# Block sums and roundings' rests moved to VectorE in longer rows, and three changes that go with it

**Profiler page.** One profiled execution on the slowest core, in us unless ns is written; L12 is line 12 of the kernel. 1 busy time (PEld: TensorE's weight loads), 2 busy tenths in 40 slices (PEclk: granted clock), 3 DMA queues, 4 the chain that ended last, 5 costly groups with the idle time before them and its releaser, 6 DMA issues.

```text
span 1954.7 us, 22250 instructions
## 1 busy us (share of the span) xinstructions
PE 1762.9 (90%) x8024; PEld 1485.1 (76%) x8024; DVE 1318.0 (67%) x1694; ACT 763.7 (39%) x1240; POOL 720.6 (37%) x373
## 2 busy tenths in 40 slices
PE   7998989899989999999999989999998798979887
PEld 6776767777777788878888877798897576868676
DVE  6747465655556421588898469878866877787776
ACT  4424242333334211454445344444444343434342
POOL 5532313132332340345556423414402626253443
PEclk9999999999999999999999989999998898989898
DMA  7746465756556546634432843243268333342521
GB/s 191 204 140 193 147 200 150 201 172 189 173 170 201 180 152 226 246 144 153 142 104 98 343 157 128 107 157 113 109 257 354 105 103 96 96 114 74 146 53 29
DMA packets 314829, 308.70 MB, mean 158 GB/s; under 512 B 142432, under 2 KB 277088, under 8 KB 311904
## 3 DMA queue, kind: packets, MB, share of 16 engines
q1 hardware_dynamic: 314720, 307.29, 48.4%
HBM read 172.49 MB, written 134.74 MB: 157 GB/s over the span
## 4 chain that ended last, share of the span: by engine, by line
PE 43%; DVE 20%; issue 3%; DMA 2%; ACT 1%; SPq 0%; ACTq 0%; DVEq 0%
PE psum L931 15%; PE psum L932 14%; PE psum L933 14%; DVE g_lo L1457 10%; DVE h_lo L1457 6%; DVE g_rows L1534 2%; DVE g_rows L1532 1%; DMA hidden_T<-g_rows 1%; DMA layer_out_T<-y_low 1%; DVE g_parts L1520 1%; ACT g_hi L1201 0%; PE psum L954 0%; DVE y_top L1470 0%; DVE kv_hi L1399 0%; ACT h_hi L1201 0%
## 5 line engine op out<-in xcount | busy, mean ns | idle before, releaser
L1457 DVE TENSOR_TENSOR g_lo<-g_raw,g_hi 128x448 fp32r<-128x448 f32 (+1 forms) x280 | 313.4, 1150 | 59.7 <-ACT g_hi L1201 59.5
L931 PE MATMUL psum<-x_hi,weights 128*128 128x512 f32 x864 | 346.3, 401 | 4.3 <-DVE x_lo L1426 3.8
L933 PE MATMUL psum<-x_lo,weights 128*128 128x512 f32 x864 | 339.4, 393 | 0.0
L932 PE MATMUL psum<-x_hi,weights 128*128 128x512 f32 x864 | 339.0, 392 | 0.0
L931 PE MATMUL psum<-g_hi,g_w 128*128 128x448 f32 (+1 forms) x560 | 230.1, 411 | 71.9 <-DVE g_lo L1457 71.9
L1445 DVE TENSOR_TENSOR hid<-psum,act_out 128x512 f32<-128x512 f32 x108 | 74.6, 691 | 286.9 <-PE psum L933 214.8
L1457 DVE TENSOR_TENSOR h_lo<-h_raw,h_hi 128x448 fp32r<-128x448 f32 (+1 forms) x210 | 230.4, 1148 | 19.6 <-ACT h_hi L1201 19.5
L1201 ACT ACTIVATE g_hi<-g_raw 128x448 fp32r<-128x448 f32 (+1 forms) x280 | 164.3, 590 | 181.3 <-PE psum L933 170.2
L931 PE MATMUL psum<-y_hi,w_in_f 128*128 128x448 f32 (+1 forms) x560 | 210.7, 376 | 23.5 <-ACT g_parts L1260 23.5
L932 PE MATMUL psum<-g_hi,g_w 128*128 128x448 f32 (+1 forms) x560 | 221.3, 395 | 0.0
L933 PE MATMUL psum<-g_lo,g_w 128*128 128x448 f32 (+1 forms) x560 | 220.2, 393 | 0.0
(11 more groups left out here) (113 smaller groups left out, 3071.5 us busy)
## 6 DMA issues: line engine op xcount, KB each, us to landing
hidden_T<-hid SPq DMA_DIRECT2D x108, 256.0 KB, 3.4
forms_w_out<-fact_forms SPq DMA_DIRECT2D x28, 896.0 KB, 6.2
hidden_T<-g_rows SPq DMA_DIRECT2D x48, 448.0 KB, 2.7
g_raw<-hidden_T SPq DMA_DIRECT2D x12, 1792.0 KB, 7.5
h_raw<-hidden_T SPq DMA_DIRECT2D x12, 1344.0 KB, 6.4
hidden_T<-g_rows SPq DMA_DIRECT2D x32, 480.0 KB, 3.0
g_raw<-hidden_T SPq DMA_DIRECT2D x8, 1920.0 KB, 8.3
forms_w_in<-fact_forms SPq DMA_DIRECT2D x32, 448.0 KB, 5.4
```

What stands on the lines that cost most here:

```text
L931: pe.matmul(acc, w_hi, xh, start=start, stop=False, skip_group_check=goes_on)
L932: pe.matmul(acc, w_lo, xh, start=False, stop=False, skip_group_check=goes_on)
L933: return pe.matmul(acc, w_hi, xl, start=False, stop=stop, skip_group_check=goes_on)
L1457: dve.tensor_tensor(of.lo[t % of.ring][:, 0:n], of.block(of.slot_of(p, i), n)[:, kt, :], of.hi[t % of.ring][:, 0:n].bitcast(F32), ALU.subt ...
```

**Starting point.**

| | us |
|---|---|
| median of 3 runs | 1957.36 (1955.87 to 1962.51) |
| profiled execution | 1956.46, its span 1954.7 |
| TensorE busy | 1762.9 (90%), mean granted clock 0.962 |
| VectorE busy | 1318.0 (67%) |
| ScalarE busy | 763.7 (39%) |
| POOL busy | 720.6 (37%) |

**Task.**

```python
# attention, 8 heads of 64: softmax of q over the head dimension, of k over the tokens
q_s = softmax(q, axis=-1); k_s = softmax(k, axis=2)
x   = q_s @ (k_s^T @ v)                    # -> [4608, 512]
# layer 1: w_gate, w_val [512, 1536], w_out [1536, 512]
h1  = silu(x @ w_gate) * (x @ w_val)
y   = h1 @ w_out
# layer 2: w_in [512, 2048], w_out2 [2048, 512]
h2  = elu(y @ w_in)                        # where(h > 0, h, exp(min(h, 0)) - 1)
out = h2 @ w_out2
```

**Modification.**

1. **Sums and rests.** POOL keeps only the four sums of a weight unit. In A the seven forms of a unit are rounded by ScalarE in one row of 1792 elements six slots after the load, and VectorE takes the rests in rows of 1024 and 768, seven and nine slots after it; the store moves to ten slots after the load, and the units move by one slot (first in chunk 1, last in chunk 8). In P, C and D all block sums and rests of y are VectorE's. Rows are longer: in P roundings and rests take pieces of three k-tiles (1344 or 1440 elements), in D of two (896 or 960); sums take half a block (three or four k-tiles). The rings hold four pieces, as many tiles as before. A sum stands in VectorE's stream right behind the rests of the half before it is needed; `lead` tells how many half forms the rests run ahead of the products (2 in P, 1 in D). y has seven buffers instead of five, so no sum is in place over a block that is still read (except one).
2. **Contraction halves.** In P and D a form runs half 0 for dp 0 and dp 1, then half 1 for dp 0 and dp 1. Forms 0, 4, 5, 6 of pair p use banks 2 (p mod 2) + dp. U6 (after form 4) and U7 (after form 5) are copied by ScalarE; C12 and C22 are added later, and form 3 is left in its bank until C12 is added.
3. **ELU.** For the top half of the features (f = 0) ScalarE computes r = Relu(-h) and exp(-r), and VectorE needs one operation, max(e - 1, h). The other half is as before.
4. SP's order in P and D follows the new times: blocks are loaded in the order r11, r12, r21, r22, and the lower results of a pair are stored in the next.

The core of the diff:

```diff
-        b_ring_at = run_of(PAIRS_AT, 2 * NB, 9) + run_of(FACT_AT, 2 * NB, 3)
+        SUB_B, SUB_D = KT1 // 2, KT2 // 4
+        b_ring_at = run_of(PAIRS_AT, 2 * NB * SUB_B, 3) + [FACT_AT]
...
             def done(self, p, i, dp):
-                return (p * 7 + i) * (self.kt + 1) + (self.kt + 1 if dp else 1)
-            def free_for(self, engine, p, i, kt):
-                t = self.seq(p, i, kt) - self.ring
+                return (p * 7 + i) * (self.pieces + 1) + (self.pieces + 1 if dp else self.in_half + 1)
+            def free_for(self, engine, p, i, s):
+                t = self.seq(p, i, s) - self.ring
                 if t >= 0:
-                    engine.wait_ge(self.p_done, t // self.kt * (self.kt + 1) + t % self.kt + 2)
-            def source_ready(self, engine, p, i, kt):
+                    f, s = divmod(t, self.pieces)
+                    engine.wait_ge(self.p_done, f * (self.pieces + 1) + s + (1 if s < self.in_half else 2))
...
-        unit_slots = [(0, 30)] + [(n, s) for n in range(1, 8) for s in (3, 15, 27)]
+        unit_slots = [(n, s) for n in range(1, 8) for s in (2, 14, 26)] + [(8, 2)]
         unit_at = dict(zip(unit_slots, range(len(units))))
         assert len(unit_at) == len(units)
+        UNIT_HI, UNIT_LO, UNIT_OUT = 6, (7, 9), 10
+        UNIT_LO_FORMS = (slice(0, 4), slice(4, 7))
...
-            def down(of, bank, p, i, dp):
+            def down(of, bank, p, i, dp, half):
                 _, n = pairs_of_tokens[p]
                 w = of.w[i]
-                for kt in range(of.kt):
-                    t = of.seq(p, i, kt)
+                for s in range(half * of.in_half, (half + 1) * of.in_half):
+                    t = of.seq(p, i, s)
                     if dp == 0:
                         pe.wait_ge(of.lo_made, t + 1)
-                    r = t % of.ring
-                    mm = product(psum[:, bank, 0:n], [w[:, half, kt, dp * P:(dp + 1) * P] for half in range(2)],
-                                 (of.hi[r][:, 0:n], of.lo[r][:, 0:n]),
-                                 kt == 0 and i in (0, 1, 2), kt == of.kt - 1, i > 2)
-                    if dp == 1 or kt == of.kt - 1:
+                    for k in range(of.piece):
+                        kt = s * of.piece + k
+                        mm = product(psum[:, bank, 0:n], [w[:, part, kt, dp * P:(dp + 1) * P] for part in range(2)],
+                                     [of.split(x, t)[:, k * n:(k + 1) * n] for x in (of.hi, of.lo)],
+                                     kt == 0 and i in (0, 1, 2), kt == of.kt - 1, i > 2)
+                    if dp == 1 or s == of.pieces - 1:
...
+                        for half in range(2):
+                            for dp in range(2):
+                                u = 2 * p + dp
+                                bank = (2 * (p % 2), 4, 6, 6, 2 * (p % 2), 2 * (p % 2), 2 * (p % 2))[i] + dp
+                                if half == 0:
+                                    if i == 0 and p < 2:
+                                        pe.wait_ge(*before[0][2 * p + dp])
+                                    elif i == 0 and of is stage_b:
+                                        pe.wait_ge(of.c21_out, u - 3)
+                                    elif i == 0:
+                                        pe.wait_ge(o_turned_made, turned(p - 2, 21, dp))
+                                    elif i in (1, 2) and p == 0:
+                                        pe.wait_ge(*before[i][dp])
+                                    elif i in (1, 2):
+                                        pe.wait_ge((of.c11_made, of.c12_made)[i - 1], u - 1)
+                                    else:
+                                        pe.wait_ge((of.p5_copied, of.p1_copied, of.u6_copied, of.u7_copied)[i - 3], u + 1)
+                                down(of, bank, p, i, dp, half)
...
+            def round_unit(u):
+                act.wait_ge(fact_summed, 4 * (u + 1))
+                if u:
+                    act.wait_ge(fact_stored, stores_of(u) * 16)
+                act.activation(fact_forms[:, 0, :, :], fact_raw[:, 0:7, :], ACT.Copy).then_inc(fact_hi_made, 1)
...
+            def round_half(of, at):
+                for p, i, s in of.pieces_of_half(at):
+                    t = of.seq(p, i, s)
+                    of.source_ready(act, p, i, s)
+                    of.free_for(act, p, i, s)
+                    if of is stage_b and t == of.ring - 1:
+                        act.wait_ge(fact_stored, stores_of(len(units)) * 16)
+                    act.activation(of.split(of.hi, t), of.rows_of(p, i, s), ACT.Copy).then_inc(of.hi_made, 1)
...
+            def down_stage(of, copy):
+                for p in range(NP):
+                    for i in range(7):
+                        if i in (3, 5, 6):
+                            copy(p, {3: "p5", 5: "u6", 6: "u7"}[i], 1)
+                        round_half(of, (p * 7 + i) * 2 + of.lead)
+                        if i == 2:
+                            copy(p, "p1", 0)
+                            copy(p, "p1", 1)
+                        if of is stage_b and p == NP - 1 and i == 6:
+                            first_y((0, 1))
+                        round_half(of, (p * 7 + i) * 2 + 1 + of.lead)
+                        if i in (2, 4, 5):
+                            copy(p, {2: "p5", 4: "u6", 5: "u7"}[i], 0)
+                        if of is stage_b and i == 0 and p:
+                            copy(p - 1, "c21", 0)
+                            copy(p - 1, "c21", 1)
+                        if of is stage_b and p == NP - 1 and i == 6:
+                            first_y((2, 3))
+                            copy(p, "c21", 0)
+                            copy(p, "c21", 1)
+                            first_y((4, 5, 6))
...
-                act.activation(c_e[x][f][:, side * n:side * n + n], of, ACT.Exp).then_inc(made, 1)
+                e = c_e[x][f][:, side * n:side * n + n]
+                if f:
+                    act.activation(e, of, ACT.Exp).then_inc(made, 1)
+                else:
+                    act.activation(e, of, ACT.Relu, scale=-1.0).then_inc(r_made, 1)
+                    act.wait_ge(r_made, u * 4 + 2 * side + x + 1)
+                    act.activation(e, e, ACT.Exp, scale=-1.0).then_inc(made, 1)
...
+            def rest_of_half(of, at):
+                for p, i, s in of.pieces_of_half(at):
+                    t = of.seq(p, i, s)
+                    dve.wait_ge(of.hi_made, t + 1)
+                    dve.tensor_tensor(of.split(of.lo, t), of.rows_of(p, i, s), of.split(of.hi, t).bitcast(F32),
+                                      ALU.subtract).then_inc(of.lo_made, 1)
+            def sum_blocks(of, p, which, half):
+                slots = of.slots(p)
+                r11, r21, r12, r22 = [of.half_of(slot, p, half) for slot in slots]
+                if which == 0:
+                    dve.wait_ge(of.raw_landed[slots[0]], 16 * (p + 1))
+                    dve.wait_ge(of.raw_landed[slots[2]], 16 * (p + 1))
+                    dve.tensor_tensor(r12, r12, r11, ALU.subtract).then_inc(of.t_made, 1)
+                    return
+                replaced = (3, 0, 1)[which - 1]
+                dve.wait_ge(of.lo_made, of.seq(p, replaced, (half + 1) * of.in_half - 1) + 1)
+                dve.wait_ge(of.t_made, of.sums(p, min(which - 1, 1), half))
+                if which == 1:
+                    dve.tensor_tensor(r22, r22, r12, ALU.subtract).then_inc(of.t_made, 1)
+                elif which == 2:
+                    dve.tensor_tensor(r11, r22, r11, ALU.subtract).then_inc(of.t_made, 1)
+                else:
+                    dve.tensor_tensor(r21, r21, r22, ALU.subtract).then_inc(of.t_made, 1)
...
+            def down_stage(of, results):
+                sums_at = {0: (0, 0), 1: (0, 1)}
+                for which in range(1, 4):
+                    for half in range(2):
+                        sums_at[5 + 2 * which + half - of.lead] = (which, half)
+                for p in range(NP):
+                    for i in range(7):
+                        for half in range(2):
+                            rest_of_half(of, (p * 7 + i) * 2 + half + of.lead)
+                            if i * 2 + half in sums_at:
+                                sum_blocks(of, p, *sums_at[i * 2 + half])
+                            if of is stage_b and p == NP - 1:
+                                if (i, half) == (5, 1):
+                                    sum_y(0, 0)
+                                    sum_y(0, 1)
+                                elif i == 6 and half == 1:
+                                    rest_of_y(0, 0)
+                            results(p, i, half)
+                            if of is stage_b and p == NP - 1 and i == 6:
+                                sum_y(0, 2 + half)
...
+                if f:
+                    dve.tensor_scalar(e, e, 1.0, 1.0, ALU.min, ALU.subtract).then_inc(m_made, 1)
```

(5 more changed lines are left out.)

605 lines of the change are left out of this document (293 added, 312 removed).

**Estimate beforehand.** D was taken as bound by VectorE and POOL excluding each other on SBUF. Savings 5 (layer 1) + 5.4 (P) + 15.6 (C) + 107.3 (D) = 133.3 us: span 1954.7 to 1821.4, + 1.8 + 0.9 = 1824; range 1803 to 1862.

**After the run.** The kernel now needs 8.3% less time.

The changed kernel takes 1796.8 us (median, 1794.7 to 1799.0), the kernel before 1959.8 (1955.9 to 1962.5): ratio 0.917, 95% interval 0.915 to 0.919. I had said 1824, range 1803 to 1862. The profiled execution has a span of 1793.9 us; against the 1821.4 that I had worked out for it, it is 27.5 us short.

What follows compares the result with a forecast made beforehand.

Steps and rivals of the forecast that it cites:

- The bound, and D: Stage D: VectorE and POOL exclude each other, 83 us per 448 pair against TensorE's 67.7; the change saves 107.3 us.
- Layer 1: the step that failed: Layer 1: less waiting for k_max and x_lo against new waits, between -16 and +8 us, taken as -5.
- The clock's allowance: Time left for the clock: 5 us in P (clock and starts), 8 in C and 8 in D.
- TensorE's own pace: Matmuls at 0.2157 us (480 tokens) and 0.2015 (448): 261.0 us for P, 348.1 each for C and D.
- The loop of 4.6 us a round: P, forms 4 to 6: VectorE and ScalarE take 4.6 us against TensorE's 3.63; stalls of 3.7 us per pair, 18.5 in P.
- rival 1: P and D: each handover costs 0.35 instead of 0.05 us, twice per round; 1860 us, chance 0.13.
- the second group's stop: C: ScalarE's wait for the store of g_rows stays behind earlier loads, shortened by 4 us; 7.0 us with the Relu.
- The boundaries' 0.7 us each: C: waits at the four boundaries between pairs shrink from 13.1 us to 0.7 each, 2.8 in all.
- D's order: D: the sum of r12 ahead of form 1's rest stalls 4.9 us at the start; later stalls 1.3 per pair.
- The tail: After D's last matmul: 4.5 us, the same as before.
- Rival 3: VectorE's long rows run at POOL's rate, 2.43 us for 896, slowing P and D; about 2200 us, chance 0.03.
- The clamp: C: half the clamp on ScalarE, 80 fewer VectorE operations (0.39 us each), 80 more Relus of 0.58.

**Why the prediction was right or wrong.**

**The bound, and D.** Right. POOL's hold on VectorE was the largest part of D's bound: block sums on POOL alone bring 66 us of D's 114 back, and the waits there are for held rests. VectorE's rates came out at 1.09, 1.56 and 2.02 us for the forecast 1.09, 1.56 and 2.03. By the Trainium skill (VectorE: DVE Perf Modes, errata) the estimates were 1.56 and 2.02; the trace agrees. But I had credited D to one cause; the halves and the banks are worth 35 and 34 us each when they alone are undone. The three add up to 136, more than 114, so they overlap: what one gives hangs on the others being in place. No run undoes two at once.

**Layer 1: the step that failed.** "Between -16 and +8, I take -5" against a measured 23, with 21 to 24 in the three kernels that isolate it. The mechanism was right and the gain for k_max and x_lo about so: the runs show 9 and 4 us for my "at most 12" and 3.8. Two terms failed. I gave layer 1 nothing for the clock, without a reason: the earlier trace rows had 0.99 there and I read that as full, but it was four falls of 3.4 us, 14 us at 1.2 GHz, of which some 7 are lost. And I set 8 us against the gain for rests ahead of h's product and k_max; no wait for h shows in any of these traces, and k_max's are 0.65 us in the mean with the rests there. Then I took 5 from the middle of the bounds. 9, 4 and 7 are 20 of the 23 us; the other 3 lie in no row. So even my bound of 16 was too small; with 23 in place of 5 the forecast would have been 1806.

**The clock's allowance: mis-sized.** I had left 5, 8 and 8 us in P, C and D, 21 in all. The trace after has one fall of 10.2 us in C and one of 6.8 in D, both begun within a stop; the slow matmuls behind them cost 2.6 and 1.6 us from start to start, and the ten stops of 0.9 to 1.4 us in P set off none. Against this I had TensorE's own pace too fast: 0.2157 and 0.2015 us from the earlier trace rows make 348.1, but D without a wait takes 353.5, P 262.3 instead of 261.0. Counting the matmuls of a short stretch takes in those that its edges cut: in the stretches of the earlier trace rows they are 0.2172 and 0.2027 us apart from start to start. Over whole stages after the change, without slow ones, it is 0.217 (480 tokens) and 0.203 (448) in P, 0.218 and 0.204 in C, 0.218 and 0.205 in D. The two errors partly cancel in C and D.

**P.** The loop of 4.6 us a round (4.4 in the trace), two late copies in each pair: right in kind, 3.7 us of stall forecast, 2.9 measured (276.9 less 262.3, over five pairs). The stage came out 8 us below the forecast: 4 from the stalls and 5 from the clock's allowance, less 1 for TensorE's pace. The slower handover of rival 1 did not come. What I did not ask is whether the row's length makes the loop; it does, and shorter rows remove it.

**C.** 7.0 forecast for the second group's stop and 10.5 measured; I had taken 4 off for a queue that had drained further, and it had not. The boundaries' 0.7 us each did not come. That the sum is right to 1 us is luck: TensorE's pace took some 4 us more than I had, the stop 3.5 more, the clock 5 less and the boundaries 2.8 less.

**D's order.** Start 4.9 forecast, 5.9 measured; the 1.3 per pair did not come.

**The tail.** I had it unchanged. It took 10.2 us instead of 4.5:

```profile
1782.60 9.55 SPq L674 DMA_DIRECT2D out_dram<-o_turned  x18
...
1785.16 0.65 DVE L1520 STREAM_TRANSPOSE o_turned<-psum 128x448 f32<-128x448 f32 x1 [1.46 <-DMA out_dram<-o_turned]
1787.23 0.65 DVE L1520 STREAM_TRANSPOSE o_turned<-psum 128x448 f32<-128x448 f32 x1 [1.42 <-DMA out_dram<-o_turned]
```

With c22 moved next to the end, six of the last pair's eight results are turned and stored in the last 15 us, over three buffers. I had looked at the new order on VectorE and not at the stores that it bunches.

**Rival 3** leaned on "half of VectorE's rests in before show 2.5 us". In the trace before 74 of the 280 g_lo take over 2 us, about a quarter. It did not come: 1.09 us for 896.

**The clamp.** Right: nothing. The Trainium skill (ScalarE: Activation LUTs, Rules for kernel authors) would give relu to VectorE; with either placement the time is the same here.

**What to carry to other kernels.**

A long two-operand elementwise instruction on POOL held VectorE's two-operand ones up to its own length here, whoever had time to spare in the mean; look for VectorE instructions with a minimum and a maximum far apart, and before moving the work, try cutting POOL's instruction (in layer 1 that gave as much). A clock of 0.99 in a long stage was several falls, and each stood at a stop that could be removed: price the stop and its fall together. Where two engines hand the same rows to and fro, the row's length is part of the latency of every handover: shorter rows with more instructions can win on an engine that is not the bound. Where two dependent steps of a side chain stand next to each other in TensorE's order, the wait between them is bare; a shift by one slot that puts products between them gave 36 us here.

**What the runs showed of the hardware.**

- Beside a POOL subtraction of 128x1792 (4.05 us) VectorE's reductions from SBUF ran at their usual 0.8 and 1.3 us, while an addition of two SBUF operands took 3.07 instead of 0.83 and ended 0.7 us after POOL. A copy to fp32r of 128x128 (kv_hi) belongs to those held: 0.91 us in the mean with the units on POOL, 0.227 without. The Trainium skill (SBUF — State Buffer, SBUF: two separate sides) calls it a lock held for the whole instruction, against VectorE operations with two SBUF inputs or in a 2-port mode; the rows agree, the length of the hold included.
- Cut into seven of 128x256, the same POOL work takes 5.48 instead of 4.05 us, and the addition 1.17.
- POOL's tensor_scalar over 128x1792 (1.83 us) stretched x_lo to 0.86 us from 0.73, and cost TensorE nothing.
- The clock fell at single stops of 1.8 us in layer 1 in five cases of twelve (the rest on POOL), at stops of 2.1 us in six of seven (all of a unit on POOL), and at none of the ten stops of 0.9 to 1.4 us in P. So the length of a stop alone does not decide.
